# Moving the large SBUF tensors of a fused attention and two-layer kernel to multiples of 1024 bytes

## The chip, the cores and the metric

The kernel runs on one core of one Trainium2 chip. The metric is the device time in microseconds (us) from launch to end, here the median of three runs: 1524.86 us (1524.83 to 1524.98). The profile is that of one execution on the same core.

## The reference

Three stages follow one another: block-local attention (chunks of 64 positions attend within themselves), a softplus layer, and a layer that takes the largest of three products. All is float32. `x` has 4608 rows (8 batches of 576) and 512 columns.

```
scores = (q_c @ k_c.T) / sqrt(64)              # 64 x 64 chunks, 8 heads x 8 batches x 9 chunks
attn   = softmax(scores)                       # sum + 1e-9 below the fraction
x      = (attn @ v_c), heads side by side      # 4608 x 512

h = x @ w_in                                   # 512 -> 2048
g = maximum(h, 0) + log1p(exp(-abs(h)))
y = g @ w_out                                  # 2048 -> 512

m   = maximum(maximum(y @ w1, y @ w2), y @ w3) # 512 -> 768
out = m @ w_out2                               # 768 -> 512
```

## The kernel before

The work goes in 9 tiles of 512 tokens. Every large product is split in three: an operand is held as a rounded part (`_hi`, type float32r) and the rest (`_lo`), and `product` (L328) issues `w_hi·x_hi` (L330), `w_lo·x_hi` (L331) and `w_hi·x_lo` (L332), each a matmul with 128x128 weights and 512 moving columns into one PSUM bank. In the calls the weights stand first and the moving operand second; in a row of the trace such as `bank<-x_hi,win_hi` the moving operand stands first. The large matmuls are:

- first phase, `hidden` (L374): weights `win_*`, moving `x_*`: 9 tiles x 16 feature blocks x 4 x 3 = 1728 matmuls;
- first phase, `output` (L388): weights `wout_*`, moving `g_*`: 1728 matmuls;
- second phase, `max_tile` (L437): moving `x_*` again, against 16 blocks of weights in the slots of `win_*` (1728 matmuls) and 2 blocks in `wx_*` (216 matmuls);
- second phase, the last product (L454 to L463): weights `wout_*` (in whose place the rounded maximum was written), moving `wx_*` (the matrix `w_out2`): 9 x 4 x 6 x 3 = 648 matmuls.

That makes 6048 matmuls of 512 columns. In the first phase `hidden` of block f is followed by `output` of block f-2, and between them, in 8 of the 16 blocks of a tile, stands a short burst of float32 matmuls for the attention of the next tile (`scores` L342 or `attend` L370). ScalarE takes abs, exp and ln and rounds (`_hi`); VectorE does the rest of the softplus (L693 to L703), makes the `_lo` parts, and does the softmax. GpSimd splits the weights in the first tile (L321, L323) and again, for the second phase, at about 830 to 930 us. SP's queue issues all DMAs. Each engine has its instructions in an order written out by hand; semaphores tie them.

SBUF is laid out by the order in which `build` opens the tensors (L66 to L109), each one directly after the one before. The addresses are bytes within a partition. The first tensor, `win_hi`, begins at byte 16512, which is 128 past a multiple of 1024. `win_*`, `wout_*`, `x_*`, `stage` and `raw` are all multiples of 2048 bytes long, so they all begin 128 past a multiple of 1024. Then come five small tensors (`ident`, `row_max`, `row_sum`, `row_den`, `row_inv`), 704 bytes together. All that is opened after them (`q_sb` to `g_lo` for the first phase, `wx_hi` to `branch_max` for the second, in the same place) is again a multiple of 2048 long and begins 832 past a multiple of 1024. Within a tensor, a moving operand begins at a multiple of 2048 bytes and a block of weights at a multiple of 512.

Of the kernel before, what the change touches and what calls it, by code (L numbers as in the profile page):

```python
# [23 lines left out]
P = 128  # L24
D = 64
TOK = 512
CH = TOK // D
# [9 lines left out]
def build(nc, q, k, v, w_in, w_out, w_max, w_out2, out):  # L37
# [19 lines left out]
    with ExitStack() as ctx:  # L57
        def sb(name, shape, dt=F32, into=ctx):
            return into.enter_context(nc.sbuf_tensor(name, shape, dt))
# [3 lines left out]

        win_hi = sb("win_hi", [P, FB, TOK], F32R)  # L66
        win_lo = sb("win_lo", [P, FB, TOK], F32R)
        wout_hi = sb("wout_hi", [P, FB, TOK], F32R)
# [3 lines left out]
        x_lo = sb("x_lo", [P, KT, TOK], F32R)  # L72
        stage = sb("stage", [P, 3, TOK])
        raw = sb("raw", [P, RAW, TOK])
        ident = sb("ident", [P, P])
        row_max = sb("row_max", [P, 2, CH])
        row_sum = sb("row_sum", [P, CH])
        row_den = sb("row_den", [P, CH])
        row_inv = sb("row_inv", [P, 2, CH])


        ph1 = ExitStack()
# [7 lines left out]


        probs_t = sb("probs_t", [P, 2, CH // 2, P], into=ph1)
        sb("unused", [P, TOK], into=ph1)
        expo = sb("expo", [P, 2, TOK], into=ph1)
        logs = sb("logs", [P, TOK], into=ph1)
        gsum = sb("gsum", [P, 2, TOK], into=ph1)
# [710 lines left out]
```

## Time and profile before

| what | value |
|---|---|
| median of three runs | 1524.86 us (1524.83 to 1524.98) |
| span of the profiled execution (first to last instruction) | 1524.1 us |
| what lies around the span (median less span) | 0.8 us |
| TensorE busy with matmuls | 1492.6 us, 98% of the span |
| VectorE busy | 875.3 us, 57% |
| ScalarE busy | 522.2 us, 34% |
| GpSimd busy | 126.3 us, 8% |
| mean granted TensorE clock | 0.996 of full speed |

In the rows further down, PE is TensorE's matmuls, PEld its weight loads (which run beside matmuls), DVE is VectorE, ACT is ScalarE, POOL is GpSimd. L330 is line 330 of the kernel. Matmuls overlap: one that is shown as 0.39 us long is followed by the next after about 0.23 us, so that what a matmul costs in a dense stretch is the distance from its start to the next start, not its length. The ends of matmuls are modelled.

### The profile page before, as it was taken

What the parts mean: (1) busy time and instruction counts of PE and PEld (TensorE: products, weight loads), DVE (VectorE), ACT (ScalarE), POOL (GpSimd) and SP (SyncE); (2) the same over time, 40 slices, a digit from 0 to 9 for tenths busy, and PEclk for the clock granted to TensorE, in tenths of its full rate; (3) what the DMA queues carried; (4) which work ended last, traced back from release to release, by engine and by line L of the source; (5) the groups of instructions that cost most, each with busy time, mean ns of one, the idle gap of its engine ahead of it and who ended that gap; (6) DMA issues with size and microseconds to landing.
All of it is one profiled execution on the core that took longest, in us unless ns stands there. A gap on an engine that the chain in (4) does not pass through costs nothing.

```text
span 1524.1 us, 19417 instructions
## 1 busy us (share of the span) xinstructions
PE 1492.6 (98%) x7216; PEld 1197.5 (79%) x7216; DVE 875.3 (57%) x1452; ACT 522.2 (34%) x893; POOL 126.3 (8%) x118
## 2 busy tenths in 40 slices
PE   5989999999999999999999999999999999999999
PEld 4767777777787777877777777888888888888887
DVE  6887887887878778788787774221222122222211
ACT  3434444444444454544444442211112111112111
POOL 5552000000000000000000760000000000000000
PEclk9999999999999999999999999999999999999999
DMA  7331111111111120201100420011010101101000
GB/s 215 89 94 52 42 43 48 41 31 58 41 48 38 31 62 21 69 21 41 48 28 0 125 69 28 14 42 56 0 55 2 53 21 34 55 0 55 7 21 28
DMA packets 70877, 69.60 MB, mean 46 GB/s; under 512 B 41664, under 2 KB 41664, under 8 KB 70848
## 3 DMA queue, kind: packets, MB, share of 16 engines
q1 hardware_dynamic: 70848, 69.23, 14.9%
q8 instruction: 17, 0.28, 0.1%
q14 instruction: 12, 0.10, 0.0%
HBM read 51.38 MB, written 17.83 MB: 45 GB/s over the span
## 4 chain that ended last, share of the span: by engine, by line
PE 90%; DVE 7%; ACT 2%; issue 1%; DMA 1%; SPq 0%; DVEq 0%; ACTq 0%
PE bank L330 29%; PE bank L332 28%; PE bank L331 28%; PE bank L342 2%; PE bank L370 2%; DVE gsum L700 1%; DVE gsum L697 1%; DVE gsum L703 1%; DVE probs_t L655 1%; ACT g_hi L499 1%; DVE gsum L693 1%; ACT expo L519 1%; ACT expo L517 0%; ACT logs L522 0%; DMA k_sb<-k_dram 0%
## 5 line engine op out<-in xcount | busy, mean ns | idle before, releaser
L330 PE MATMUL bank<-x_hi,win_hi 128*128 128x512 f32 x1152 | 458.8, 398 | 11.7 <-DVE gsum L703 11.6
L332 PE MATMUL bank<-x_lo,win_hi 128*128 128x512 f32 x1152 | 450.8, 391 | 0.0
L331 PE MATMUL bank<-x_hi,win_lo 128*128 128x512 f32 x1152 | 450.2, 391 | 0.0
L330 PEld LDWEIGHTS bank<-x_hi,win_hi 128*128 128x128 f32 x1152 | 216.6, 188 | 71.1 <-DVE gsum L703 16.7
L332 PEld LDWEIGHTS bank<-x_lo,win_hi 128*128 128x128 f32 x1152 | 216.8, 188 | 47.3
L331 PEld LDWEIGHTS bank<-x_hi,win_lo 128*128 128x128 f32 x1152 | 216.9, 188 | 44.0
L330 PE MATMUL bank<-g_hi,wout_hi 128*128 128x512 f32 x576 | 227.5, 395 | 1.7 <-DVE g_lo L667 1.7
L332 PE MATMUL bank<-g_lo,wout_hi 128*128 128x512 f32 x576 | 227.2, 394 | 0.0
L331 PE MATMUL bank<-g_hi,wout_lo 128*128 128x512 f32 x576 | 227.0, 394 | 0.0
L499 ACT CAST g_hi<-gsum 128x512 fp32r<-128x512 f32 x144 | 89.3, 620 | 388.5 <-DVE gsum L703 343.8
L745 DVE TENSOR_TENSOR branch_max<-bank,first_branch 128x512 f32<-128x512 f32 x54 | 37.4, 692 | 298.3 <-PE bank L332 280.4
L667 DVE TENSOR_TENSOR g_lo<-gsum,g_hi 128x512 fp32r<-128x512 f32 x144 | 105.9, 735 | 71.5 <-ACT g_hi L499 71.5
L579 ACT CAST wout_hi<-branch_max 128x512 fp32r<-128x512 f32 x54 | 33.5, 621 | 302.7 <-DVE branch_max L749 302.7
L330 PEld LDWEIGHTS bank<-g_hi,wout_hi 128*128 128x128 f32 x576 | 108.1, 188 | 28.2 <-DVE g_lo L667 2.5
L332 PEld LDWEIGHTS bank<-g_lo,wout_hi 128*128 128x128 f32 x576 | 107.7, 187 | 26.5
L331 PEld LDWEIGHTS bank<-g_hi,wout_lo 128*128 128x128 f32 x576 | 108.1, 188 | 25.7
L697 DVE TENSOR_TENSOR gsum<-logs,gsum 128x512 f32<-128x512 f32 x144 | 108.3, 752 | 22.0 <-ACT logs L522 19.3
L655 DVE STREAM_TRANSPOSE probs_t<-probs 32x256 f32<-32x256 f32 x256 | 111.5, 435 | 3.6
L700 DVE TENSOR_TENSOR gsum<-gsum,expo 128x512 f32<-128x512 f32 x144 | 108.8, 756 | 4.9
L517 ACT ACTIVATE expo<-bank 128x512 f32<-128x512 f32 x144 | 85.4, 593 | 50.7 <-PE bank L332 50.4
L703 DVE SCALAR_TENSOR_TENSOR gsum<-bank,gsum 128x512 f32<-128x512 f32 x144 | 99.6, 692 | 4.9
L749 DVE TENSOR_TENSOR branch_max<-bank,branch_max 128x512 f32<-128x512 f32 x54 | 37.4, 692 | 109.3 <-PE bank L332 109.3
(76 smaller groups left out, 1396.8 us busy)
## 6 DMA issues: line engine op xcount, KB each, us to landing
q_sb<-q_dram SPq DMA_DIRECT2D x36, 256.0 KB, 2.9
k_sb<-k_dram SPq DMA_DIRECT2D x72, 128.0 KB, 3.5
v_sb<-v_dram SPq DMA_DIRECT2D x36, 256.0 KB, 2.7
out_dram<-stage SPq DMA_DIRECT2D x36, 256.0 KB, 2.0
y_scratch<-stage SPq DMA_DIRECT2D x32, 256.0 KB, 2.1
y_raw<-y_scratch SPq DMA_DIRECT2D x32, 256.0 KB, 3.1
raw<-w_out_dram SPq DMA_DIRECT2D x22, 256.0 KB, 2.9
raw<-w_max_dram SPq DMA_DIRECT2D x18, 256.0 KB, 2.6
```

The source lines that it names most:

```text
L330: pe.matmul(ps, w_hi, x_hi_, start=start, stop=False)
L331: pe.matmul(ps, w_lo, x_hi_, start=False, stop=False)
L332: return pe.matmul(ps, w_hi, x_lo_, start=False, stop=stop)
L499: nc.scalar.copy(g_hi[:, f % 2], gsum[:, f % 2]).then_inc(g_hi_done, 1)
L517: nc.scalar.activation(expo[:, f % 2], h_ps[f % 2][:], ACT.Abs).then_inc(abs_done, 1)
L655: step = nc.vector.transpose(probs_t[to, :, :, q_], src[:, :, :, l])
L667: nc.vector.tensor_tensor(g_lo[:, f % 2], gsum[:, f % 2], g_hi[:, f % 2].bitcast(F32), ALU.subtract).then_inc(g_split, 1)
L697: nc.vector.tensor_tensor(gsum[:, b], logs[:], gsum[:, b], ALU.subtract)\
L700: nc.vector.tensor_tensor(gsum[:, b], gsum[:, b], expo[:, b], ALU.add)\
L703: nc.vector.scalar_tensor_tensor(out=gsum[:, b], in0=h_ps[b][:], scalar=0.0, in1=gsum[:, b], op0=ALU.max, op1=ALU.add)\
L745: nc.vector.tensor_tensor(branch_max[:, b], max_ps[b][1][:], first_branch[:, b], ALU.max).then_inc(two_done, 1)
L749: nc.vector.tensor_tensor(branch_max[:, b], max_ps[b][2][:], branch_max[:, b], ALU.max).then_inc(three_done, 1)
```

## The change

A filler of 896 bytes is opened ahead of `win_hi`, which so begins at byte 17408 = 17 x 1024. The five small tensors move into a slab of 2048 bytes that was unused, between `probs_t` and `expo`, and a filler of 1344 bytes takes up the rest of it (512 + 192 + 1344 = 2048). So `q_sb` and `wx_hi` begin at 177152 = 173 x 1024. In all, `win_*`, `wout_*`, `x_*`, `stage` and `raw` move up by 896 bytes, and the tensors after them by 192 bytes. Every engine has the same instructions in the same order with the same waits; only addresses differ.

```diff
+        sb("to_slab", [P, TOK // 2 - 32])
         win_hi = sb("win_hi", [P, FB, TOK], F32R)
         win_lo = sb("win_lo", [P, FB, TOK], F32R)
         wout_hi = sb("wout_hi", [P, FB, TOK], F32R)
...
         raw = sb("raw", [P, RAW, TOK])
-        ident = sb("ident", [P, P])
-        row_max = sb("row_max", [P, 2, CH])
-        row_sum = sb("row_sum", [P, CH])
-        row_den = sb("row_den", [P, CH])
-        row_inv = sb("row_inv", [P, 2, CH])
...
         probs_t = sb("probs_t", [P, 2, CH // 2, P], into=ph1)
-        sb("unused", [P, TOK], into=ph1)
+        ident = sb("ident", [P, P], into=ph1)
+        row_max = sb("row_max", [P, 2, CH], into=ph1)
+        row_sum = sb("row_sum", [P, CH], into=ph1)
+        row_den = sb("row_den", [P, CH], into=ph1)
+        row_inv = sb("row_inv", [P, 2, CH], into=ph1)
+        sb("fill", [P, TOK - P - 6 * CH], into=ph1)
         expo = sb("expo", [P, 2, TOK], into=ph1)
```

## Rows read from the trace of the kernel before

**Rows 1.** The page's busy shares and its 40 slices.

```profile
PE 1492.6 (98%) x7216; PEld 1197.5 (79%) x7216; DVE 875.3 (57%) x1452; ACT 522.2 (34%) x893; POOL 126.3 (8%) x118
...
PE   5989999999999999999999999999999999999999
...
PEclk9999999999999999999999999999999999999999
```

**Rows 2.** The chain of work that ended last, by engine.

```profile
PE 90%; DVE 7%; ACT 2%; issue 1%; DMA 1%; SPq 0%; DVEq 0%; ACTq 0%
```

**Rows 3.** TensorE's waits, whole span: total us, times, longest.

```profile
PE bank L330 <- DVE gsum L703: 11.6, 9, 2.6
...
PE bank L342 <- DMA k_sb<-k_dram: 3.6, 2, 2.6
...
PE bank L370 <- DMA v_sb<-v_dram: 1.5, 1, 1.5
```

**Rows 4.** Busy us by stretch: PE, PEld, DVE, ACT, POOL (count), clock, DMA, GB/s.

```profile
0.00:130.00 130.00, 104.01 (x580) 80.99 (x581) 104.27 (x161) 48.55 (x87) 69.73 (x70) 0.96 0.44 124
130.00:830.00 700.00, 700.00 (x3638) 554.80 (x3637) 563.52 (x1005) 326.65 (x556) 0.00 (x0) 1.00 0.13 40
830.00:930.00 100.00, 97.66 (x417) 77.27 (x416) 76.17 (x94) 44.08 (x75) 56.54 (x48) 1.00 0.29 84
930.00:1524.00 594.00, 590.95 (x2586) 484.46 (x2584) 131.37 (x194) 102.92 (x176) 0.00 (x0) 1.00 0.08 28
41.70:45.00 3.30, 3.30 (x9) 2.61 (x8) 2.91 (x4) 1.09 (x2) 3.14 (x4) 0.50 0.33 79
```

**Rows 5.** Line L330, 1000 to 1480 us: count, duration ns min/median/max.

```profile
L330 PE MATMUL bank<-x_hi,win_hi x476: 388/389/395, 1000.3 to 1479.5; 128*128 128x512 f32 x159
...
L330 PE MATMUL bank<-wx_hi,wout_hi x168: 394/394/394, 1043.2 to 1454.3; 128*128 128x512 f32 x168
...
L330 PE MATMUL bank<-x_hi,wx_hi x56: 392/392/392, 1037.7 to 1437.5; 128*128 128x512 f32 x56
```

**Rows 6.** Line L331, 150 to 800 us, in the same columns.

```profile
L331 PE MATMUL bank<-x_hi,win_lo x424: 387/389/398, 150.3 to 800.0; 128*128 128x512 f32 x142
...
L331 PE MATMUL bank<-g_hi,wout_lo x420: 394/394/394, 155.0 to 799.3; 128*128 128x512 f32 x140
```

**Rows 7.** TensorE in order of time, second phase: start us, length us.

```profile
1059.95 0.39 PE L330 MATMUL bank<-x_hi,win_hi 128*128 128x512 f32 x1
...
1103.49 0.39 PE L330 MATMUL bank<-x_hi,wx_hi 128*128 128x512 f32 x1
...
1108.99 0.39 PE L330 MATMUL bank<-wx_hi,wout_hi 128*128 128x512 f32 x1
...
1125.79 0.39 PE L330 MATMUL bank<-x_hi,win_hi 128*128 128x512 f32 x1
```

**Rows 8.** TensorE in order of time, first phase, two blocks.

```profile
402.56 0.39 PE L330 MATMUL bank<-g_hi,wout_hi 128*128 128x512 f32 x1
...
405.36 0.39 PE L330 MATMUL bank<-x_hi,win_hi 128*128 128x512 f32 x1
...
408.10 0.39 PE L330 MATMUL bank<-g_hi,wout_hi 128*128 128x512 f32 x1
...
412.35 0.39 PE L331 MATMUL bank<-x_hi,win_lo 128*128 128x512 f32 x1
...
414.88 0.39 PE L330 MATMUL bank<-g_hi,wout_hi 128*128 128x512 f32 x1
```

**Rows 9.** The chain in order of time, 820 to 930 us: start us, us, work.

```profile
841.20 0.61 ACT expo L517
...
869.18 0.70 DVE gsum L703
```

**Rows 10.** TensorE in order of time, at half the clock, first tile.

```profile
41.73 0.63 PE L332 MATMUL bank<-x_lo,win_hi 128*128 128x512 f32 x1
...
44.30 0.63 PE L332 MATMUL bank<-x_lo,win_hi 128*128 128x512 f32 x1
```

## The prediction

> **What bounds the kernel now.** I read the page's busy shares first, then the chain, TensorE's waits, the stretches, and last the distances between single matmuls, since nothing but addresses changes.
>
> TensorE is busy 98% of the span and its slices read 9 from the third on [rows 1]; the chain that ended last is 90% TensorE [rows 2]. Between 130 and 830 us TensorE is busy for 700 of 700 us, with VectorE at 563.5 and ScalarE at 326.7 below it; from 930 us on it is 591 of 594 [rows 4]. What it waits for is little: 11.6 us for VectorE's `gsum`, 3.6 and 1.5 us for the first loads [rows 3], and the first 130 us hold 26 of the 31.5 idle us (130 less 104.01 in rows 4, 1524.1 less 1492.6). So the end is set by how far apart the 6048 matmuls of 512 columns start.
>
> Those distances are not all the same, though the matmuls have one shape. I divide the time between two starts by the number of matmuls between:
> - moving `x`, weights `win`: 1059.95 to 1103.49, 192 matmuls (16 blocks of 12): 226.8 ns [rows 7];
> - moving `x`, weights `wx`: 1103.49 to 1108.99, 24: 229.2 ns [rows 7];
> - moving `wx`, weights `wout`: 1108.99 to 1125.79, 72: 233.3 ns [rows 7];
> - moving `g`, weights `wout`: 402.56 to 405.36, 12: 233.3 ns [rows 8];
> - moving `x`, weights `win`, in the first phase, after a block of `g`: 405.36 to 408.10, 12: 228.3 ns; after an attention burst: 412.35 to 414.88, 11: 230.0 ns [rows 8].
>
> That the pieces are typical is seen in the lengths: 394 ns is the shortest, the median and the longest of 168 `wx·wout` matmuls, 392 of 56 `x·wx`, and 476 `x·win` have the median 389 [rows 5]; in the first phase all 420 `g·wout` of a line take 394, and `x·win` goes from 387 to 398 [rows 6]. The length is the distance plus about 161 to 162 ns, so these are 226.8, 229 to 230 and 233.3 ns again, and the spread in the first phase is 225 to 236 ns.
>
> Sorted by layout it reads so. Both operands 128 past a multiple of 1024 (`x·win`): 226.8. Weights at 832: 229.2. Moving operand at 832: 233.3. The weights' 512-byte steps within a block make no difference. The second phase shows that no other engine's work makes it, VectorE and ScalarE being busy 22% and 17% there [rows 4] and every `wx·wout` of line L330 alike [rows 5].
>
> **The change, part by part.** *The five small tensors leave the middle.* With that, the distance in bytes between moving operand and weights becomes a multiple of 512 for all four products, as it is today for `x·win` alone. *The filler at the base* shifts everything together, from 128 to 0 past a multiple of 1024. So after the change all products stand to one another as `x·win` does now, and what is not shown by the trace is only what the common shift by 128 does. I price the first part from the rows and bound the second.
>
> First part, each matmul taken to 226.8 ns:
> - `g·wout`: 1728 x (233.3 - 226.8) = 11.3 us, less 0.4 for the 64 that are followed by an attention burst, whose distance is another: 10.9;
> - `wx·wout`: 648 x 6.56 = 4.3 us;
> - `x·wx`: 216 x 2.4 = 0.5 us;
> - `x·win` in the first phase: half of the blocks at 228.3 and half at 230.0 make 229.2; 1728 x 2.4 = 4.1 us. I take it that this excess over 226.8 is left behind by the change from a `g` block to an `x` block: it is absent in the long run of `x·win` [rows 7].
>
> Together 19.8 us. Not all is on the path. In the first 130 us TensorE waits for VectorE, which is held up beside GpSimd's splitting (69.7 us busy there) [rows 4]; of some 1.4 us saved on its about 290 matmuls (7% of the first phase's 3456) I count half, so 0.7 goes. From 841.2 to 869.9 the chain runs through ScalarE and VectorE [rows 9], again beside GpSimd: 28.7 us x 2% = 0.6 goes. Left are 18.6 us. Elsewhere VectorE does not become late: 563.5 us of 700 [rows 4] become 563.5 of about 688, 82%, and TensorE has no idle time there now that could grow.
>
> Second part, the common shift. The nearest rows are the extremes of the present distances: 387 - 162 = 225 and 398 - 162 = 236 ns [rows 6]. If every matmul went to the one it would be 6048 x 1.8 = 11 us less, to the other 6048 x 9.2 = 56 us more than after the first part. The lowest bound is the half clock: 41.73 to 44.30, 6 matmuls, 428 ns at a granted clock of 0.50 [rows 4, 10], the lower of TensorE's two levels; half of it, 214 ns, is what 512 columns need at the upper level when nothing holds them up, and would be 77 us less. I take 0, since a shift of both operands alike keeps their distance, and the shift of the weights by 512 bytes from one block to the next already shows no effect.
>
> What else moves: the loads of the first `k_sb` and `v_sb` land at other addresses. TensorE waits 5.1 us for them [rows 3]; bounds are 5.1 us saved and as much lost, and I take 0, since they wait for a transfer's latency, not for its last bytes. The other engines' operations matter only where they are on the path, in the first tile and in the 28.7 us above; a change of 1% of their 104 and 76 us in these stretches is under 2 us either way.
>
> Sum: 1524.1 - 18.6 = 1505.5 us of span, and 0.8 us lie around it (median 1524.9, span 1524.1): 1506.3. I say 1506. Its own range is 1502 (nothing lost in the first tile, loads a little earlier) to 1511 (`x·win` of the first phase stays at 229.2).
>
> A rule of the Trainium skill speaks against this: the page "TensorE: Matmul & The Clock Gate", section "Step-by-step: what each phase is for", says that weight loads and the moving operand have read ports of their own, so that loading the next weights takes nothing from the running matmul; and "SBUF — State Buffer", "Who interferes with whom", lets TensorE wait for nobody. By these no address could matter, and the sum would be 0. The rows do not bear it out: the same shape takes 389, 392 or 394 ns by its operands [rows 5].
>
> **Rivals.** *No change, 1524.9 us.* The tensors at 832 are also those at the upper end of the partition (from byte 176960 on), and `x`, `win` and `wout` those below. If the distance goes with the region and not with the offset, 192 bytes more change nothing. For it: in the rows the two can't be told apart. Against: `wout` and `win` lie 65 KB apart and `x_hi` and `x_lo` 8 KB, and yet all of L330 to L332 show one distance within `x·win` and within `g·wout`. Same time if TensorE's ports behave as the skill's sentence above has it.
>
> *The common shift helps as well, to 1495 us or lower.* At 225 ns everywhere: 1506 - 11 = 1495; with half the way to the bare 214 ns: 1506 - 38 = 1468; all of it: 1429. For it: 226.8 ns is still 13 ns above the bare columns, so something is still in the way in the best pair. Against: no matmul at the full clock shows less than about 224. The Trainium skill ("TensorE: Matmul & The Clock Gate", "Back-to-back issue gap") gives columns over 2.4 GHz plus 2.5 ns, 215.8 ns; no row here shows it, and by it the time would be an estimated 1440.
>
> *Slower, 1544 us.* The shift puts all operands at the start of a 1024-byte piece at once, and the moving reads and weight loads that now run offset in absolute position meet: the 233.3 ns of `g·wout` then hold everywhere. `x·win` loses 1728 x 6.56 = 11.3 us in the second phase and 1728 x 4.1 = 7.1 in the first, `x·wx` 0.9: 19.3 us. It decides from a common distance of 230.1 ns on, which is the mean over the 6048 today. For it: distances up to 236 do occur in `x·win` [rows 6]. Against: the pair that already has equal offsets is the fastest.
>
> **How the numbers follow.** Forecast 0.60; the shift helps too 0.15; no change 0.15; slower 0.10. Forecast and further gain are faster, 0.75. Under 0.2% (3 us, about what a measurement of this kernel can tell from no change) lies only the second rival, 0.15. The range goes from 1486 to 1526: it holds the forecast, no change, and the part of the further gain down to a third of the way to 214 ns, together about 0.82.
>
> **What would show it.** Right: L330 to L332 show 389 ns as the median for `g·wout`, `wx·wout` and `x·wx`; the stretch after 930 us is shorter by some 4.8 us and that from 130 to 830 by some 12; `x·win` of the second phase stays at 226.8. Wrong: 394 stays for `g·wout` (region, not offset), or `x·win` itself moves (the absolute place counts), down or up. Wrong in the sum but not in the mechanism: TensorE's waits for `gsum` grow past 11.6 us, so that VectorE takes back what TensorE gains.

## The result, and the profile after

The changed kernel takes 1508.78 us in the median of four runs (1507.20 to 1509.33); the kernel before 1524.86. The ratio is 0.989 with an interval of 0.9877 to 0.9902: 16 us faster. 1506 was forecast. The profiled execution has a span of 1507.5 us and took 1509.29.

Below, *spacing* is the time between the starts of neighbouring matmuls in a dense stretch, and *difference* is the start of the moving operand less the start of the weights in bytes, modulo 256 where nothing else is said. The new lines stand one lower in the file: L330 to L332 are now L331 to L333.

The first lines of the page after, and of its chain, answer to [rows 1, 2]:

```profile
PE 1475.5 (98%) x7216; PEld 1199.8 (80%) x7216; DVE 877.6 (58%) x1452; ACT 520.6 (35%) x893; POOL 125.4 (8%) x118
...
PE 87%; DVE 8%; ACT 3%; issue 1%; DMA 0%; SPq 0%; DVEq 0%; ACTq 0%
```

TensorE is busy for 17.1 us less and still 98% of the span; no other engine's busy time moved by more than 2.3 us. So the time came out of the matmuls. Line L331 between 1000 and 1480 us, with count and shortest, median and longest ns, answers to [rows 5]:

```profile
L331 PE MATMUL bank<-x_hi,win_hi x483: 389/389/389, 999.7 to 1479.8; 128*128 128x512 f32 x161
...
L331 PE MATMUL bank<-wx_hi,wout_hi x168: 389/389/389, 1031.0 to 1438.3; 128*128 128x512 f32 x168
...
L331 PE MATMUL bank<-x_hi,wx_hi x56: 389/389/389, 1025.5 to 1422.0; 128*128 128x512 f32 x56
```

394 and 392 have become 389, and the spread of `x·win` is gone. Averaged over all starts in the second phase the spacing is 226.7 ns in each of the three products (before: 226.8, 233.3, 228.9), and for `g·wout` between 130 and 830 us it is 226.7 as well (before 233.3). Its line between 150 and 800 us, where [rows 6] have 394:

```profile
L331 PE MATMUL bank<-g_hi,wout_hi x428: 389/389/389, 154.0 to 800.0; 128*128 128x512 f32 x143
```

In the first phase, in order of time (start us, length us), answering to [rows 8]:

```profile
400.45 0.39 PE L331 MATMUL bank<-x_hi,win_hi 128*128 128x512 f32 x1
...
403.17 0.39 PE L331 MATMUL bank<-g_hi,wout_hi 128*128 128x512 f32 x1
...
407.35 0.40 PE L332 MATMUL bank<-x_hi,win_lo 128*128 128x512 f32 x1
...
409.86 0.39 PE L331 MATMUL bank<-g_hi,wout_hi 128*128 128x512 f32 x1
```

A block of `x·win` that follows a block of `g·wout` takes 2.72 us for 12, 226.7 ns (before 228.3). One that follows an attention burst takes 2.51 us for 11, 228.2 ns (before 230.0): part of that excess stays. The means of all such blocks between 130 and 830 us, first start left out, are 226.8 (before 228.6) and 228.6 (before 230.4).

Where in the run the time went is seen by comparing the start of the same matmul in both kernels: the first large one, three in the first tile that follow a wait for VectorE (in brackets the idle time of TensorE and what ended it), one shortly before GpSimd splits the weights again, the first one of the second phase, and the last. Of the kernel before:

```profile
32.05 0.50 PE L330 MATMUL bank<-x_hi,win_hi 128*128 128x512 f32 x1
...
81.83 0.50 PE L330 MATMUL bank<-x_hi,win_hi 128*128 128x512 f32 x1 [1.40 <-DVE gsum L703]
...
110.95 0.50 PE L330 MATMUL bank<-x_hi,win_hi 128*128 128x512 f32 x1 [1.73 <-DVE gsum L703]
...
125.75 0.50 PE L330 MATMUL bank<-x_hi,win_hi 128*128 128x512 f32 x1 [2.50 <-DVE gsum L703]
...
829.92 0.39 PE L330 MATMUL bank<-g_hi,wout_hi 128*128 128x512 f32 x1
...
928.27 0.39 PE L330 MATMUL bank<-x_hi,win_hi 128*128 128x512 f32 x1
...
1520.55 0.40 PE L332 MATMUL bank<-wx_lo,wout_hi 128*128 128x512 f32 x1
```

And of the changed kernel:

```profile
31.02 0.50 PE L331 MATMUL bank<-x_hi,win_hi 128*128 128x512 f32 x1
...
81.35 0.63 PE L331 MATMUL bank<-x_hi,win_hi 128*128 128x512 f32 x1 [2.04 <-DVE gsum L704]
...
110.50 0.50 PE L331 MATMUL bank<-x_hi,win_hi 128*128 128x512 f32 x1 [1.95 <-DVE gsum L704]
...
125.23 0.50 PE L331 MATMUL bank<-x_hi,win_hi 128*128 128x512 f32 x1 [2.54 <-DVE gsum L704]
...
818.20 0.39 PE L331 MATMUL bank<-g_hi,wout_hi 128*128 128x512 f32 x1
...
916.75 0.39 PE L331 MATMUL bank<-x_hi,win_hi 128*128 128x512 f32 x1
...
1504.04 0.39 PE L333 MATMUL bank<-wx_lo,wout_hi 128*128 128x512 f32 x1
```

1.0 us is saved ahead of the first large matmul, 10.5 us in the first phase (896.2 to 885.7) and 5.0 us in the second (592.3 to 587.3). The 10.5 us are not spread evenly: the lead of the changed kernel falls from 1.0 to 0.5 us in the first tile (32.05 to 125.75), grows by 11.2 to 11.7 us at 829.92, and falls to 11.5 us by 928.27. TensorE's waits, answering to [rows 3]:

```profile
PE bank L331 <- DVE gsum L704: 12.6, 8, 2.9
...
PE bank L343 <- DMA k_sb<-k_dram: 2.9, 2, 2.2
PE bank L331 <- DVE g_lo L668: 1.8, 2, 1.0
PE bank L371 <- DMA v_sb<-v_dram: 1.2, 1, 1.2
```

The waits for the first loads are 4.1 us instead of 5.1, that for `gsum` 12.6 instead of 11.6. And the changed execution had a stretch at half the granted clock in the first tile that the one before did not have (columns as in [rows 4]):

```profile
81.60:85.00 3.40, 3.40 (x9) 2.65 (x9) 2.92 (x6) 2.10 (x4) 0.10 (x1) 0.50 0.00 0
```

At 427 ns instead of 227 its 3.4 us hold eight matmuls instead of fifteen, about 1.6 us. It did not delay what follows: the changed kernel was 0.48 us ahead at 81.83, before the stretch, and 0.45 at 110.95, after it. Between them the kernel before waits for `gsum` twice more (0.60 us at 89.28, 0.48 at 102.38) and the changed one not at all.

### The profile page after: what moved, and what is told of

Read it like the earlier page. It is cut to its first block, busy times and chain, and to the rows that moved or that the text cites. A ratio compares the mean times of both kernels' runs of the same rounds, so it can differ in the third digit from the quotient of the medians.

```text
span 1507.5 us, 19417 instructions
## 1 busy us (share of the span) xinstructions
PE 1475.5 (98%) x7216; PEld 1199.8 (80%) x7216; DVE 877.6 (58%) x1452; ACT 520.6 (35%) x893; POOL 125.4 (8%) x118
## 4 chain that ended last, share of the span: by engine, by line
PE 87%; DVE 8%; ACT 3%; issue 1%; DMA 0%; SPq 0%; DVEq 0%; ACTq 0%
PE bank L331 28%; PE bank L332 27%; PE bank L333 27%; PE bank L343 2%; PE bank L371 2%; DVE gsum L701 2%; DVE gsum L698 2%; DVE gsum L704 1%; ACT g_hi L500 1%; DVE gsum L694 1%; ACT expo L520 1%; DVE probs_t L656 1%; ACT expo L518 1%; ACT logs L523 0%; DMA k_sb<-k_dram 0%
## 5 line engine op out<-in xcount | busy, mean ns | idle before, releaser
L331 PE MATMUL bank<-x_hi,win_hi 128*128 128x512 f32 x1152 | 458.8, 398 | 13.0 <-DVE gsum L704 12.6
L332 PE MATMUL bank<-x_hi,win_lo 128*128 128x512 f32 x1152 | 451.1, 392 | 0.0
L333 PE MATMUL bank<-x_lo,win_hi 128*128 128x512 f32 x1152 | 450.0, 391 | 0.0
L331 PEld LDWEIGHTS bank<-x_hi,win_hi 128*128 128x128 f32 x1152 | 217.1, 188 | 72.1 <-DVE gsum L704 17.7
L333 PEld LDWEIGHTS bank<-x_lo,win_hi 128*128 128x128 f32 x1152 | 217.5, 189 | 46.3
L332 PEld LDWEIGHTS bank<-x_hi,win_lo 128*128 128x128 f32 x1152 | 217.3, 189 | 42.6
L331 PE MATMUL bank<-g_hi,wout_hi 128*128 128x512 f32 x576 | 224.3, 389 | 1.8 <-DVE g_lo L668 1.8
L332 PE MATMUL bank<-g_hi,wout_lo 128*128 128x512 f32 x576 | 224.1, 389 | 0.0
L333 PE MATMUL bank<-g_lo,wout_hi 128*128 128x512 f32 x576 | 224.0, 389 | 0.0
L331 PEld LDWEIGHTS bank<-g_hi,wout_hi 128*128 128x128 f32 x576 | 108.2, 188 | 25.2 <-DVE g_lo L668 2.6
L333 PEld LDWEIGHTS bank<-g_lo,wout_hi 128*128 128x128 f32 x576 | 108.1, 188 | 22.5
L332 PEld LDWEIGHTS bank<-g_hi,wout_lo 128*128 128x128 f32 x576 | 108.1, 188 | 22.4
```

The lines of the kernel that those rows point to most:

```text
L331: pe.matmul(ps, w_hi, x_hi_, start=start, stop=False)
L332: pe.matmul(ps, w_lo, x_hi_, start=False, stop=False)
L333: return pe.matmul(ps, w_hi, x_lo_, start=False, stop=stop)
```

## The experiments

The spacings given are means over all starts of a product in its phase (in the first phase those between 130 and 830 us), without those that a wait or an attention burst follows and without the first start after a burst.

**Without the filler at the base.** Only the small tensors are moved; all large tensors then begin 128 past a multiple of 1024.

```diff
-        sb("to_slab", [P, TOK // 2 - 32])
```

> The changed kernel without the filler at the base: all large tensors begin 128 past a multiple of 1024 instead of 0. Theory A (only the distance between moving operand and weights counts, modulo 512 bytes): all four products stay at 226.7 ns, time within 2 us of the changed kernel's 1508.8. Theory B (each operand's own place counts, multiples of 128 bytes being good): also 226.7 ns and about 1508.8. Theory C (the multiple of 1024 itself is what helps): the gain is lost in part, over 1514.

Measured: 1510.45 us (1508.99 to 1511.11) against 1525.21 for the kernel before on the same chip, ratio 0.9902 (0.9877 to 0.9927). Line L330, 1000 to 1480 us:

```profile
L330 PE MATMUL bank<-x_hi,win_hi x482: 389/389/389, 1000.0 to 1479.4; 128*128 128x512 f32 x161
L330 PE MATMUL bank<-wx_hi,wout_hi x168: 389/389/389, 1030.6 to 1438.0; 128*128 128x512 f32 x168
L330 PE MATMUL bank<-x_hi,wx_hi x56: 389/389/389, 1025.2 to 1421.6; 128*128 128x512 f32 x56
```

All four products stand at 226.7 ns. The filler at the base and the multiple of 1024 give nothing that can be measured; theory C falls.

**The filler at the base alone**, put into the kernel before. 

> The kernel before with the filler at the base alone: win, wout and x at 0, the tensors behind the small ones at 704 past a multiple of 1024; the distances between operands are those of the kernel before. Theory A: g by wout and wx by wout stay at 233.3 ns, x by wx near 229, time 1524.9 within 2 us. Theory B: the same, since 704 is an odd multiple of 64. Theory C: x by win gets better than 226.7 ns or the time falls below 1522.

```diff
+        sb("to_slab", [P, TOK // 2 - 32])
         win_hi = sb("win_hi", [P, FB, TOK], F32R)
```

Measured: 1525.57 us (1523.59 to 1527.12), ratio 0.9999 (0.9988 to 1.0011). Line L331, 1000 to 1480 us, is that of [rows 5] again, to the ns:

```profile
L331 PE MATMUL bank<-x_hi,win_hi x476: 388/389/395, 1000.2 to 1479.4; 128*128 128x512 f32 x159
...
L331 PE MATMUL bank<-wx_hi,wout_hi x168: 394/394/394, 1044.5 to 1455.6; 128*128 128x512 f32 x168
...
L331 PE MATMUL bank<-x_hi,wx_hi x56: 392/392/392, 1039.0 to 1438.8; 128*128 128x512 f32 x56
```

So the common shift of all tensors by 896 bytes does nothing, and `win`, `wout` and `x` on multiples of 1024 do nothing as long as the others stand 704 bytes off.

**All tensors at 832**, the place of `g` and `wx` before. 

> A filler of 704 bytes at the base, the small tensors in the slab: every large tensor begins 832 past a multiple of 1024, the place that was slow before, but all distances are multiples of 512. Theory A: 226.7 ns in all four products, about 1508.8 us. Theory B (own place, odd multiples of 64 being bad): 233 ns or more in all four, x by win too, about 1540 us or more. Theory C: over 1514.

```diff
-        sb("to_slab", [P, TOK // 2 - 32])
+        sb("to_slab", [P, 176])
```

Measured: 1508.84 us (1506.66 to 1511.26), ratio 0.9885 (0.9859 to 0.9912). Line L331:

```profile
L331 PE MATMUL bank<-x_hi,win_hi x482: 389/389/389, 1000.3 to 1479.7; 128*128 128x512 f32 x161
L331 PE MATMUL bank<-wx_hi,wout_hi x168: 389/389/389, 1032.9 to 1440.2; 128*128 128x512 f32 x168
L331 PE MATMUL bank<-x_hi,wx_hi x56: 389/389/389, 1027.5 to 1423.9; 128*128 128x512 f32 x56
```

And `g·wout`, 150 to 800 us:

```profile
L331 PE MATMUL bank<-g_hi,wout_hi x426: 389/389/389, 149.9 to 796.0; 128*128 128x512 f32 x142
```

This tells A from B: the very place at which `g` and `wx` were slow is as good as any when the weights stand there too. It is a matter of where the operands stand to one another, and it also ends the rival of the region: here `g` and `wx` lie at the same addresses as in the kernel before, and their spacing is 226.7 instead of 233.3 ns.

**Other differences.** Four kernels have paddings between the tensors (here that of the first; the others have other sizes), so that each run shows four differences at once. In the last one the tensors also begin 16 bytes in.

```diff
-        sb("to_slab", [P, TOK // 2 - 32])
...
         wout_lo = sb("wout_lo", [P, FB, TOK], F32R)
...
+        sb("pad0", [P, 64], into=ctx)
         x_hi = sb("x_hi", [P, KT, TOK], F32R)
...
-        sb("fill", [P, TOK - P - 6 * CH], into=ph1)
...
+        sb("fill", [P, 432], into=ph1)
...
+        sb("pad_wx", [P, 80], into=ph2)
         wx_hi = sb("wx_hi", [P, EXTRA, TOK], F32R, into=ph2)
```

> A look at four distances (moving less weights, modulo 512 bytes) in one kernel: x by win 256, g by wout 128, wx by wout 64, x by wx 192; win and wout at 128 past a multiple of 512. Theory A: x by wx shows 233.3 ns, the figure of the kernel before at distance 192, though its operands lie elsewhere; the other three show new figures, each the same in all blocks of its product. Theory B: x (at 384) by win and g (at 256) by wout, all multiples of 128, show 226.7 ns; wx at 192 as moving operand shows 233.3 and as weights 229.

> Four more distances, after a distance of 256 was seen to act as 0 (226.7 ns) and 64 as 320: x by win 32, g by wout 224, wx by wout 192, x by wx 96 (modulo 256). Theory A with a period of 256 bytes: wx by wout shows 233.3 ns at 192 as in the kernel before and as x by wx did; the other three lie between 226.7 and 234, 0 being the best of all. Rival: some distance between the multiples of 64 lies under 224 ns, and a kernel laid out by it would beat both.

> Distances x by win 160, g by wout 96, wx by wout 128, x by wx 32 (modulo 256). Theory A: wx by wout at 128 shows 232.8 ns, as g by wout did there; g by wout at 96 and x by wx at 32 show the figures that the other products show there in the run beside this. Rival (the figure belongs to the product, not to the distance): they differ by over 1 ns.

> Distances that are odd multiples of 16 bytes: x by win 16, g by wout 240, wx by wout 48, x by wx 224 (modulo 256). Theory A: x by wx shows 233.2 ns as g by wout did at 224; the three new ones lie between 226.7 and 235. Rival: one of them lies under 226 ns, and a layout by it beats the changed kernel, by 6 us for each ns.

In the first of these kernels the groups of lines (here L324, 1000 to 1480 us: count, busy us, mean ns) read so; for `x·wx` it is 396 where before it was 392:

```profile
L324 PE MATMUL bank<-x_hi,win_hi 128*128 128x512 f32 x479 | 186.3, 389 | 0.0
...
L324 PE MATMUL bank<-wx_hi,wout_hi 128*128 128x512 f32 x168 | 65.9, 392 | 0.0
...
L324 PE MATMUL bank<-x_hi,wx_hi 128*128 128x512 f32 x56 | 22.1, 396 | 0.0
```

All spacings together, by the difference (second phase for `x` and `wx`, 130 to 830 us for `g`):

| difference, bytes mod 256 | spacing, ns |
|---|---|
| 0 | 226.7 (all four products; `x·win` at 256 too) |
| 16 | 231.7 (`x·win`) |
| 32 | 233.3 (`x·win`), 233.3 (`x·wx`) |
| 48 | 230.0 (`wx·wout`) |
| 64 | 228.9 (`x·wx`, before), 229.1 (`wx·wout`) |
| 96 | 233.0 (`x·wx`), 233.8 (`g·wout`) |
| 128 | 232.8 (`g·wout`), 233.3 (`wx·wout`) |
| 160 | 234.2 (`x·win`) |
| 192 | 233.3 (`g·wout` and `wx·wout` before, `x·wx`, `wx·wout`) |
| 224 | 233.3 (`g·wout`), 227.7 (`x·wx`, its operands 16 bytes off a multiple of 32) |
| 240 | 234.5 (`g·wout`) |

The difference tells the mean spacing to about 1 ns, whichever product it is and wherever its operands lie, with one exception: `x·wx` at 224 was expected at 233.2 ns and stood at 227.7. Both its operands begin 16 bytes off a multiple of 32 (in the other products of that run only the moving one does), while `g·wout` at 224 stood on multiples of 32. Nor do single starts agree as the means do: at 192 those of `wx·wout` are 233 or 234 ns apart throughout, those of `x·wx` from 229 to 236; at 0, in the second phase of the changed kernel, all are 226 or 227. So the difference modulo 256 is not the whole rule; what else counts was not tried further. 0 is the best of all differences tried. The times, one run of each, go the same way: 1523.4, 1545.5, 1548.5 and 1536.7 us, against 1525.2, 1528.6, 1528.6 and 1526.0 for the kernel before on the same chips. The rival, a layout that beats the changed kernel, was not found.

**Half the weights.** 

> The changed kernel in whose last product (wx by wout, 648 matmuls) each weight load has 64 columns instead of 128, so half of the output rows are left out; moving operand and place as before. Theory D (the 13 ns above the bare 213.3 are taken by the reading of the next weights, one delay for so many bytes): the distance falls by half of the excess, to 220 ns, and the kernel to about 4 us less than the changed one. Rival (the 13 ns belong to the moving operand itself): 226.7 ns stay.

```diff
-                    tok = slice(P * b, P * b + P)
+                    tok = slice(P * b, P * b + D)
...
-                        mm = product(out_ps[b % 2][:], wout_hi[:, m, tok], wout_lo[:, m, tok],
+                        mm = product(out_ps[b % 2][0:D], wout_hi[:, m, tok], wout_lo[:, m, tok],
```

Measured: 230.0 ns, more than with whole weights, though the load itself fell from 188 to 134 ns; 1509.56 us (one run; the kernel before took 1528.56 on that chip, the changed one was not run there). The groups, 1000 to 1480 us:

```profile
L332 PE MATMUL bank<-wx_hi,wout_lo 128*64 128x512 f32 x168 | 66.1, 394 | 0.0
L331 PE MATMUL bank<-wx_hi,wout_hi 128*64 128x512 f32 x168 | 66.1, 393 | 0.0
L333 PE MATMUL bank<-wx_lo,wout_hi 128*64 128x512 f32 x168 | 65.5, 390 | 0.0
```

Theory D, a delay for so many bytes of weights, falls; so does the plain form of its rival, since the spacing changed with the weights.

**Fewer moving columns.** 

> The changed kernel with fewer moving columns in two products: wx by wout has 448 of 512, g by wout 480 of 512, so part of the outputs is left out; all places as in the changed kernel. After halving the weights did not lower the distance. Theory F (one fixed delay for each matmul, set by how the two streams of reads stand to one another modulo 256 bytes): wx by wout, whose 1792 bytes are 7 times 256, keeps the whole excess of 13.3 ns over its bare 186.7, so 200.0 ns; g by wout, 1920 bytes or 7.5 times 256, has another excess, between 11 and 24 ns over 200.0. Rival G (a delay in proportion to the columns read): 198.3 ns and 212.5 ns.

```diff
-                    product(y_ps[d][:], wout_hi[:, f, w], wout_lo[:, f, w],
-                            g_hi[:, f % 2], g_lo[:, f % 2], f == 0, f == FB - 1).then_inc(y_step, 1)
+                    product(y_ps[d][:, 0:480], wout_hi[:, f, w], wout_lo[:, f, w],
+                            g_hi[:, f % 2, 0:480], g_lo[:, f % 2, 0:480], f == 0, f == FB - 1).then_inc(y_step, 1)
...
-                        mm = product(out_ps[b % 2][:], wout_hi[:, m, tok], wout_lo[:, m, tok],
-                                     w2_hi[m], w2_lo[m], m == 0, m == MB - 1)
+                        mm = product(out_ps[b % 2][:, 0:448], wout_hi[:, m, tok], wout_lo[:, m, tok],
+                                     w2_hi[m][:, 0:448], w2_lo[m][:, 0:448], m == 0, m == MB - 1)
```

Measured: 202.7 ns for 448 columns and 216.5 for 480, that is 16.0 and 16.5 ns over the bare columns (13.3 with 512; the bare 213.3 ns are half of the 426.7 measured at half the clock); 1484.99 us (one run). G, in proportion to the columns, falls: its 198.3 and 212.5 are 4 ns too low. F is nearer, but its 200.0 for 448 columns is missed by 2.7 ns. In these two widths the excess did not shrink with the work; what sets its size within 13 to 21 ns is not settled.

**Reads in another order.** 

> The changed kernel with reads in another order, so that rows or columns of intermediate results are permuted: the weights of the first phase's x by win are taken every fourth column of a block of 512, those of g by wout every second column of 256, and the moving operand of wx by wout runs through its even columns first and then its odd ones. Theory F: the weights' and the moving operand's position modulo 256 bytes now go by at another pace, so the distances leave 226.7 ns in all three, to between 214 and 240; one of them under 220 ns would point to a faster kernel. Rival G: the moving operand alone counts, so the two products with other weights stay at 226.7 ns and only wx by wout changes.

```diff
-                    w = slice(P * kt, P * kt + P)
+                    w = slice(kt, TOK, KT)
...
-                    w = slice(P * d, P * d + P)
+                    w = slice(2 * P * (d // 2) + d % 2, 2 * P * (d // 2) + 2 * P, 2)
...
-                                     w2_hi[m], w2_lo[m], m == 0, m == MB - 1)
+                                     w2_hi[m].rearrange("p (a b) -> p b a", b=2),
+                                     w2_lo[m].rearrange("p (a b) -> p b a", b=2), m == 0, m == MB - 1)
```

Measured: 1680.27 us (one run). `x·win` of the first phase with every fourth column 235.0 ns, `g·wout` with every second 233.5, both far from 226.7 although their tensors and moving reads are as in the changed kernel. So the weights' reads do enter: G falls. `wx·wout`, whose moving operand goes by every second column, takes 453 ns. The groups, 1000 to 1480 us, with `x·wx` unchanged beside it:

```profile
L333 PE MATMUL bank<-wx_lo,wout_hi 128*128 128x512 f32 x137 | 86.5, 632 | 0.0
L331 PE MATMUL bank<-wx_hi,wout_hi 128*128 128x512 f32 x137 | 86.4, 631 | 0.0
L331 PE MATMUL bank<-x_hi,wx_hi 128*128 128x512 f32 x48 | 18.7, 389 | 0.0
```

None came under 220 ns, so these orders point to no faster kernel.

## Why the prediction was right

*TensorE sets the end, and the spacing is the price.* Right: the span fell by 16.6 us and TensorE's busy time by 17.1. The second phase became 5.0 us shorter (4.8 forecast), the part from 125.75 to 829.92 us 11.2 (some 12 forecast for 130 to 830).

*All products go to the spacing of `x·win`.* Right to 0.1 ns for `g·wout`, `wx·wout` and `x·wx`: 10.9, 4.3 and 0.5 us were forecast, and the spacings summed over all their starts give 10.9, 4.3 and 0.5. The condition that was named, the offset between moving operand and weights, is what the experiments show: moved in the middle alone (1510.4) the gain is there, moved at the base alone (1525.6) it isn't. The prediction named multiples of 512 bytes; 256 did as well (`x·win`, 226.7).

*The common shift costs and brings nothing.* Right, and the step on which the range hung most: the kernels at 128, 0 and 832 past a multiple of 1024 have the same 226.7 ns and times of 1510.4, 1508.8 and 1508.8.

*`x·win` of the first phase.* Too high: of 4.1 us forecast, 2.4 came (229.2 to 227.8 ns over the whole phase, 227.6 between 130 and 830 us). The prediction laid the whole excess to the change from `g` to `x`. That part went, in both kinds of blocks (228.6 to 226.8 and 230.4 to 228.6 ns). An attention burst leaves an excess of its own: after the burst's first start come 235.9, 228.3, 232.5 and 230.8 ns, then 226.7. These four values stand in the kernel before, too, behind the first start after a `g` block. After a burst they stay: 63 such blocks x 11 starts x 1.9 ns are 1.3 us of the missing 1.7.

*What is lost off the path.* Too small. 1.3 us were forecast: half of 1.4 in the first tile, and 0.6 beside the second splitting. The spacings of the first phase sum to 13.8 us saved (10.9, 2.4, and 0.5 for the 63 starts of `g·wout` that a burst follows, 327 to 318 ns, for which nothing had been taken), and the phase gained 10.5, so 3.3 were lost. They were lost in the two places that were named, but there nothing of the saving came through: in the first tile the lead fell by 0.5 us and from 829.92 to 928.27 by 0.2, while TensorE waited for VectorE (12.6 us for `gsum` instead of 11.6). Why VectorE ended half a microsecond later in the first tile is not shown. The stretch at half the clock is not the cause, as the equal leads before and after it show. In the prediction's working for the first tile, 324 large matmuls start in the first 130 us (580 in [rows 4] less 256 of the attention) and not 290; they are 9% of the phase, and 1.4 us is 9% of 15.0.

Against this loss the first loads came 1.0 us earlier, for which 0 was taken within bounds of 5.1. It is not shown that the change did it: the kernel with all at 832 has `k_sb` and `v_sb` at the addresses of the kernel before, and its TensorE waits 7.0 us for them (4.2 and 2.8) instead of 5.1, so at the same addresses these waits differ by more than the 1.0 us.

*What lies around the span.* 0.8 us was mis-sized, but the saving does not hang on it. It took the span of one execution from the median of others; in every run since, the time of a run stands 1.8 us over its own span (1509.29 and 1507.5). The sum is the median before less 18.6 us; between the medians 16.1 came. So 2.5 of the 2.8 us of the miss are saving that did not come, and the rest is the rounding from 1506.3 to 1506.

*The range.* Its lower end, 1486, is 20 us below the forecast, a quarter of the 77 us on the way to 214 ns and not the third that the prediction names. Nothing hangs on it here.

*The rivals.* No change: refuted by the result, and its mechanism, the region, by the kernel with all at 832. A further gain: not seen, and no difference tried goes under 226.7 ns. Slower by a common shift: refuted.

*The rule of ports of its own* ("TensorE: Matmul & The Clock Gate", "Step-by-step: what each phase is for", and "SBUF — State Buffer", "Who interferes with whom", in the Trainium skill) would have left the time as it was. With one shape at 227 to 234 ns by nothing but addresses, the measurement decides against it for these float32r products.

## What to carry to other kernels

When TensorE bounds a kernel of float32r matmuls, compare the spacing of matmuls of one shape by their operands: where one product runs at 227 ns and another at 233, look at where the moving operand and the weights start, modulo 256 bytes, before looking at any engine. Here it is enough that small tensors do not stand between large ones with an odd size; the absolute multiple was of no matter (0, 128 and 832 past a multiple of 1024 were tried). A rival explanation by place and one by difference look alike until everything is shifted together.

## What the runs showed that was not expected

- A float32r moving operand read by every second column takes 453 ns for 512 columns, twice the 226.7 of the same columns read in a row, with the weights as before.
- Weights taken every fourth column lengthen the load from 188 to 310 ns and every second to 194, but the spacing grows to 235 and 233.5 ns only.
- Half the weight columns take 54 ns off the load and nothing off the spacing (230.0 against 226.7).
- 13.3 ns over the bare 213.3 remain at the best difference. At half the clock no such excess is seen: the spacing of `x·win` is 426.7 ns there, 512 cycles at 1.2 GHz. Neither half the weights nor fewer columns take them away; their cause stays open, and so does the reason for the period of 256 bytes. Blocks of weights lie multiples of 512 bytes apart, so no change of layout here tells whether the weights of the running matmul or those of the next one count.
